# First attention unit of an attention-plus-two-MLP kernel: zero matmuls ahead, key sums tile by tile, operands prepared by other engines

### What is the reference?

```python
# q, k, v: (4, 8, 576, 64), w_phi: (64, 128)
def phi(x):
    proj = np.einsum('bhsd,df->bhsf', x, w_phi)
    proj = proj - np.max(np.abs(proj), axis=-1, keepdims=True)
    return np.concatenate([np.exp(proj), np.exp(-proj)], axis=-1)
q_p, k_p = phi(q), phi(k)
kv = np.einsum('bhsf,bhsd->bhfd', k_p, v)
z = np.sum(k_p, axis=2)
x = einsum('bhsf,bhfd->bhsd', q_p, kv) / (einsum('bhsf,bhf->bhs', q_p, z)[..., None] + 1e-6)
x = x.transpose(0, 2, 1, 3).reshape(2304, 512)
x = np.maximum(x @ w_in, 0) ** 2 @ w_out                          # 512 -> 2048 -> 512
x = (1 / (1 + np.exp(-(x @ w_gate))) * (x @ w_val)) @ w_out2      # 512 -> 1536 -> 512
```

### What was edited?

All of it lies in the first unit and ahead of it. VectorE first clears `num[:, 0]`; TensorE runs five 256-column fp32 matmuls on these zeros, and ScalarE copies one column of them, before anything has landed. The second load of `w_phi` is issued by ScalarE's queue and not by SyncE's. ScalarE, not VectorE, makes the top of `w_diag`; VectorE, not GpSimd, makes the rest of the first third of the keys. The first unit has a TensorE list of its own: both signs of the key sums of `g = 0` run tile by tile as the groups of exponentials come (`sum_first_kv`), between the projections; its values have a semaphore of their own. ScalarE copies the sums before the first query exponentials. The tops of the first two weight blocks and of the first block's sums are cast by VectorE between its shifts of the second unit's keys, not by ScalarE, and GpSimd's work beside them is put in another order.

```diff
--- before.py
+++ after.py
@@ -145,6 +145,7 @@
         first_k_landed = [sem(f"first_k_landed{i}") for i in range(CUTS)]
         q_landed = sem("q_landed")
         v_landed = [sem(f"v_landed{i}") for i in range(2)]
+        first_v_landed, warm_set = sem("first_v_landed"), sem("warm_set")
         proj_done, max_done, shift_done, k_exp_done = sem("proj_done"), sem("max_done"), sem("shift_done"), sem("k_exp_done")
         kv_done, kv_ready = sem("kv_done"), sem("kv_ready")
         q_turned, q_exp_done, num_done, den_ready = sem("q_turned"), sem("q_exp_done"), sem("num_done"), sem("den_ready")
@@ -369,21 +370,22 @@
                                                 ALU.subtract)
                 r.then_inc(x_lo, 1)
 
-            def prepare_first(g):
-                if g == 0:
-                    block_sums(0)
-                else:
-                    blocks_rest(0)
-                    sums_rest(0)
-                    block_sums(1)
-                    blocks_rest(1)
-
-            for m in range(CUTS):
+            pool.wait_ge(k_lo, 1)
+            for m in range(1, CUTS):
                 rest(True, 0, m)
             set_v_one(pool, nc.gpsimd, 1)
             for m in range(CUTS):
                 rest(False, 0, m)
-            unit(lambda keys, m: rest(keys, 1, m), prepare_first)
+            for m in range(CUTS):
+                rest(True, 1, m)
+            rest(False, 1, 0)
+            block_sums(0)
+            rest(False, 1, 1)
+            blocks_rest(0)
+            sums_rest(0)
+            block_sums(1)
+            rest(False, 1, 2)
+            blocks_rest(1)
             with pool.Fori(0, BATCHES - 1) as b:
                 unit(lambda keys, m: rest(keys, 2 * b + 2, m), lambda g: divide(2 * b, g, b, 0))
                 unit(lambda keys, m: rest(keys, 2 * b + 3, m), lambda g: divide(2 * b + 1, g, b, 1))
@@ -447,9 +449,10 @@
 
             def load_v(u, s):
                 for g in range(2):
+                    here = first_v_landed if isinstance(u, int) and u == 0 and g == 0 else v_landed[s]
                     for lo, hi, t0, t1, at in v_parts:
                         sp.dma_start(v_one[s][lo:hi, g, at:at + t1 - t0, 0:D],
-                                     v_n[u, lo:hi, g, t0:t1, :]).then_inc(v_landed[s], 16)
+                                     v_n[u, lo:hi, g, t0:t1, :]).then_inc(here, 16)
 
 
             def load_first_k(m):
@@ -507,7 +510,6 @@
                 keep_dn(0)
 
             sp.dma_start(w_diag[0:D, 0, :], w_phi).then_inc(w_phi_in, 16)
-            sp.dma_start(w_diag[D:P, 1, :], w_phi).then_inc(w_phi_in, 16)
             for m in range(1, CUTS):
                 load_first_k(m)
             load_q(0)
@@ -584,8 +586,10 @@
             def sum_kv(u, g, sign, s, landed):
                 if sign == 0:
                     pe.wait_ge(k_exp_done, KB * u + KB)
-                    if g == 0:
-                        pe.wait_ge(v_landed[s], 2 * len(v_parts) * 16 * landed)
+                    if isinstance(u, int) and u == 0:
+                        pe.wait_ge(v_landed[0], len(v_parts) * 16)
+                    elif g == 0:
+                        pe.wait_ge(v_landed[s], len(v_parts) * 16 * (2 * landed - (1 if s == 0 else 0)))
                     if g == 1 or not (isinstance(u, int) and u == 0):
                         pe.wait_ge(kv_ready, 2 * u + g)
                 mm = nc.tensor.matmul(kv_ps[:, sign, 0:2 * D + 2], k_feat[s][:, MID, g, sign],
@@ -599,6 +603,55 @@
                                               skip_group_check=True)
                 if sign == 1:
                     mm.then_inc(kv_done, 1)
+
+            def sum_first_kv(j):
+
+                pe.wait_ge(k_exp_done, j + 1)
+                if j == 0:
+                    pe.wait_ge(first_v_landed, len(v_parts) * 16)
+                for sign in range(2):
+                    for t in (0, 1) if j == 0 else (5, MID) if j == MID // 2 else range(2 * j, min(2 * j + 2, TILES)):
+                        if t == MID:
+                            mm = nc.tensor.matmul(kv_ps[:, sign, 0:2 * D + 2], k_feat[0][:, MID, 0, sign],
+                                                  v_one[0][:, 0, MID:MID + 2, :].rearrange("p e f -> p (e f)"),
+                                                  start=False, stop=False, skip_group_check=True)
+                        else:
+                            e, at = (0, t) if t < MID else (1, t + 1)
+                            mm = nc.tensor.matmul(kv_ps[:, sign, e * (D + 1):(e + 1) * (D + 1)],
+                                                  k_feat[0][:, t, 0, sign], v_one[0][:, 0, at, :],
+                                                  start=sign == 0 and t == 0, stop=t == TILES - 1, skip_group_check=True)
+                if j == KB - 1:
+                    mm.then_inc(kv_done, 1)
+
+            def first_unit(nxt):
+                for j in range(4):
+                    project(0, j, True)
+                sum_first_kv(0)
+                sum_first_kv(1)
+                project(0, 4, True)
+                project(0, 0, False)
+                sum_first_kv(2)
+                project(0, 1, False)
+                sum_first_kv(3)
+                project(0, 2, False)
+                sum_first_kv(4)
+                pe.wait_ge(ident_set, 1)
+                turn_q(0, 0)
+                project(0, 3, False)
+                project(0, 4, False)
+                turn_q(0, 1)
+                sum_kv(0, 1, 0, 0, 1)
+                nxt(0)
+                turn_q(0, 2)
+                nxt(1)
+                sum_kv(0, 1, 1, 0, 1)
+                nxt(2)
+                turn_q(0, 3)
+                weigh(0, 0, 0)
+                turn_q(0, 4)
+                nxt(3)
+                nxt(4)
+                turn_q(0, 5)
 
             def turn_q(u, j):
 
@@ -657,11 +710,12 @@
                 nxt(4)
                 turn_q(u, 5)
 
+            pe.wait_ge(warm_set, 1)
+            zeros = num[:, 0].rearrange("p r s -> p (r s)")
+            for _ in range(5):
+                nc.tensor.matmul(kv_ps[:, 0, :], zeros[:, 0:P], zeros[:, P:P + 256], start=True, stop=True)
             pe.wait_ge(w_phi_lo, 1)
-            for j in range(KB):
-                project(0, j, True)
-            pe.wait_ge(ident_set, 1)
-            unit(0, 0, 1, lambda h: None, lambda j: project(1, j, True))
+            first_unit(lambda j: project(1, j, True))
             with pe.Fori(0, BATCHES - 1) as b:
                 unit(2 * b + 1, 1, b + 1, lambda h: weigh(2 * b, h, 0), lambda j: project(2 * b + 2, j, True))
                 unit(2 * b + 2, 0, b + 2, lambda h: weigh(2 * b + 1, h, 1), lambda j: project(2 * b + 3, j, True))
@@ -798,8 +852,12 @@
                 cut(True, 0)
                 late(1)
                 cut(True, 1)
-                q_exp(u, 0)
-                copy_kv(u, 0, s)
+                if isinstance(u, int) and u == 0:
+                    copy_kv(u, 0, s)
+                    q_exp(u, 0)
+                else:
+                    q_exp(u, 0)
+                    copy_kv(u, 0, s)
                 late(2)
                 q_exp(u, 1)
                 cut(True, 2)
@@ -857,21 +915,21 @@
                     act.wait_ge(y_summed, y_before(PAIRS[0] * (t + 1)))
                 nc.scalar.copy(x_ops[:, i, 0], src).then_inc(x_hi, 1)
 
+            act.dma_start(w_diag[D:P, 1, :], w_phi).then_inc(w_phi_in, 16)
             act.dma_start(k_in[:, 0:CUT], k_t[0, :, 0:CUT]).then_inc(first_k_landed[0], 16)
+            act.wait_ge(warm_set, 1)
+            nc.scalar.copy(den[:, 0, 0, 0:1], num[:, 0, 0, 0:1])
+            act.wait_ge(diag_zero, 2)
+            act.wait_ge(w_phi_in, 32)
+            nc.scalar.copy(w_diag_split[:, 0, :], x[:, 0, 0:2 * DF]).then_inc(w_phi_hi, 1)
             for m in range(CUTS):
                 top(True, m, None)
             for j in range(KB):
                 k_exp(0, j, 0)
                 if j < CUTS:
                     top(False, j, 1)
-            def prepare_first(h):
-                if h == 2:
-                    blocks_top(0)
-                if h == 3:
-                    sums_top(0)
-                    blocks_top(1)
-
-            unit(0, 0, prepare_first, lambda j: k_exp(1, j, 1), lambda keys, m: top(keys, m, 1 if keys else 2))
+
+            unit(0, 0, lambda h: None, lambda j: k_exp(1, j, 1), lambda keys, m: top(keys, m, 1 if keys else 2))
             with act.Fori(0, BATCHES - 1) as b:
                 unit(2 * b + 1, 1, lambda h: copy_num(2 * b, h), lambda j: k_exp(2 * b + 2, j, 0),
                      lambda keys, m: top(keys, m, 2 * b + (2 if keys else 3)))
@@ -1030,16 +1088,34 @@
                 nxt(4)
                 late(1, 2)
 
+            def first_blocks_top(u):
+                dve.wait_ge(a_landed[u], 16)
+                nc.vector.tensor_copy(up_w[u][:, 0, 0:3, :], a_raw[:, u, 0:3, :]).then_inc(up_hi, 1)
+
+            def first_sums_top():
+                dve.wait_ge(s_set, 4)
```

(18 more changed lines are left out.)

### What does the profiler show before the change?

One profiled execution on the slowest core, in us unless ns is written; L12 is line 12 of the kernel. 1 busy time (PEld: TensorE's weight loads), 2 busy tenths in 40 slices (PEclk: granted clock), 3 DMA queues, 4 the chain that ended last, 5 costly groups with the idle time before them and its releaser, 6 DMA issues.

```text
span 997.4 us, 15625 instructions
## 1 busy us (share of the span) xinstructions
PE 985.5 (99%) x5728; PEld 941.1 (94%) x5728; DVE 584.9 (59%) x937; ACT 414.6 (42%) x674; POOL 544.9 (55%) x557
## 2 busy tenths in 40 slices
PE   6999999999999999999999999999999999999998
PEld 6899999989999999999999999999899999999997
DVE  5687778965445454554545456555655555555555
ACT  5877777885446333252333633333321113021110
POOL 4733333599998732545317998999921332531111
PEclk9999999999999999999999999999999999999999
DMA  7222223316779755554552635775985555665531
GB/s 206 76 80 73 82 73 120 118 65 243 271 248 354 276 193 187 202 189 160 193 186 93 268 145 232 291 285 234 349 311 199 203 228 212 222 241 213 190 117 63
DMA packets 45216, 191.77 MB, mean 192 GB/s; under 512 B 22240, under 2 KB 24288, under 8 KB 32096
## 3 DMA queue, kind: packets, MB, share of 16 engines
q1 hardware_dynamic: 45008, 190.72, 53.1%
q10 hardware_dynamic: 144, 0.20, 0.1%
HBM read 134.81 MB, written 56.10 MB: 191 GB/s over the span
## 4 chain that ended last, share of the span: by engine, by line
PE 95%; DVE 2%; ACT 1%; issue 1%; SPq 1%; DMA 0%; POOL 0%; DVEq 0%
PE y_ps L727 20%; PE ab_ps L704 16%; PE y_ps L731 15%; PE d_ps L704 13%; PE b_ps L704 9%; PE a_ps L704 6%; PE num_ps L627 6%; PE kv_ps L597 4%; PE proj_ps L578 4%; PE q_tr_ps L609 1%; DVE den L1013 1%; PE kv_ps L591 1%; DVE row_max L997 1%; SPq L451 0%; DMA a_raw<-w_in 0%
## 5 line engine op out<-in xcount | busy, mean ns | idle before, releaser
L345 POOL TENSOR_TENSOR g_split<-hid,g_split 128x384 fp32r<-128x384 f32 x168 | 166.4, 1018 | 315.0 <-ACT g_split L942 315.0
L1113 DVE TENSOR_TENSOR x<-y_ps,x 128x384 f32<-128x384 f32 (+1 forms) x258 | 155.1, 603 | 126.9 <-PE y_ps L727 81.1
L727 PE MATMUL y_ps<-g_split,dn_w 128*128 128x384 f32 x1152 | 203.3, 334 | 0.4 <-DVE x L1110 0.4
L727 PEld LDWEIGHTS y_ps<-g_split,dn_w 128*128 128x128 f32 x1152 | 199.9, 188 | 0.7 <-DVE x L1110 0.7
L704 PE MATMUL ab_ps<-x_ops,up_w 128*128 128x384 f32 x900 | 171.2, 335 | 0.0
L704 PEld LDWEIGHTS ab_ps<-x_ops,up_w 128*128 128x128 f32 x900 | 157.9, 188 | 1.2
L731 PE MATMUL y_ps<-dn_w,g_split 128*128 128x512 f32 x648 | 150.3, 390 | 0.0
L731 PEld LDWEIGHTS y_ps<-dn_w,g_split 128*128 128x128 f32 x648 | 121.2, 188 | 25.3 <-issue 0.6
L704 PE MATMUL d_ps<-x_ops,up_w 128*128 128x384 f32 x720 | 144.1, 334 | 0.0
L704 PEld LDWEIGHTS d_ps<-x_ops,up_w 128*128 128x128 f32 x720 | 126.5, 188 | 0.0
L704 PE MATMUL b_ps<-x_ops,up_w 128*128 128x384 f32 x540 | 108.1, 334 | 0.0
(11 more groups left out here) (68 smaller groups left out, 1214.7 us busy)
## 6 DMA issues: line engine op xcount, KB each, us to landing
up_w<-up_kept SPq DMA_DIRECT2D x40, 1792.0 KB, 7.3
up_kept<-up_w SPq DMA_DIRECT2D x20, 1792.0 KB, 9.5
dn_w<-dn_kept SPq DMA_DIRECT2D x28, 1024.0 KB, 4.8
dn_kept<-dn_w SPq DMA_DIRECT2D x14, 1024.0 KB, 7.0
d_raw<-w_out SPq DMA_DIRECT2D x14, 512.0 KB, 4.7
q_in<-q_t SPq DMA_DIRECT2D x8, 576.0 KB, 3.8
out<-x SPq DMA_DIRECT2D x18, 256.0 KB, 6.1
v_one<-v_n SPq DMA_DIRECT2D x32, 128.0 KB, 3.5
```

The costliest lines, as they stand in the source:

```text
L345: nc.gpsimd.tensor_tensor(g_split[:, q % 2, 1, at, :], hid[:, u % 3, at, :], g_split[:, q % 2, 0, at, :].bitcast(F32), ALU.subtract).then_ ...
L727: mm = nc.tensor.matmul(y_ps[:, o % 3, 0:HALF], dn_w[:, q % 2, wp, c, r % KC * P:(r % KC + 1) * P], g, start=c == 0 and m == 0, stop=c == ...
L1113: nc.vector.tensor_tensor(to, of, to, ALU.add).then_inc(y_summed, 1)
```

### How fast was the old version?

| | |
|---|---|
| time, median of 3 (us) | 999.44 (999.04 to 999.64) |
| the profiled execution's own time / its span (us) | 999.22 / 997.4 |
| mean granted TensorE clock | 0.998 |
| TensorE matmul busy | 985.5 us, 99% of the span |
| VectorE / ScalarE / GpSimd busy | 584.9 / 414.6 / 544.9 us |
| end of the last turn of the first unit (us from the span's start) | 34.2 |

### What was predicted before the run?

After the start the kernel was taken as bound by TensorE. VectorE's earlier finish (4.2 us) and ScalarE's casts given away (0.4 us) summed to 4.6 us, giving 994.8 us, range 992.9 to 997.6 us.

### What happened to the run time?

The edit hardly moved the run time (-0.38%).

The changed kernel takes 995.31 us (994.51 to 995.74, 5 executions) against 999.28 us (999.04 to 999.64, 5 executions) on the same chip: a ratio of 0.9962, 95% interval 0.9951 to 0.9973, so 4.0 us less. The profiled execution took 995.74 us with a span of 993.9 us, 3.5 us less than the 997.4 us before.

The account below looks back on a forecast made before the run.

Parts of the forecast that it names:

- The sum of 4.6 us: Whole kernel: 4.2 us from VectorE finishing keys and queries earlier, plus 0.4 us from casts ScalarE gives away.
- After the start TensorE is the limit, so what the first unit wins is kept: From 200 to 990 us TensorE is busy 789.39 of 790 us, so first-unit gains should stay to the end.
- The zeros move the slow matmuls into idle time: Start: zeros from about 1.5 to 5.8 us, 0.85 us each; first projection gains nothing, the next run at 0.77 us.
- VectorE paces keys and queries from 6.9 to 20.2 us, 4.2 us earlier than before: First unit: about 1.4 us a full group, 13 us in all, ending near 20.2 against 24.5; key sums fit in its shadow.
- The queries starve VectorE, which waits 1.63 and 1.64 us: Before 34.2 us: VectorE waits 1.63 and 1.64 us for projections standing behind whole key sums, counted as lost time.
- ScalarE held TensorE's turns by 0.4 us, and the casts that it gives away are worth 0.4 more: Near 32 us: ScalarE held TensorE's turns about 0.4 us; giving away 2.7 us of casts wins 0.4 us.
- The 0.50 clock of 14 to 16 us costs up to 1.7 us if it comes again: First unit, 14 to 16 us: if only the earlier half-clock stretch returns, it costs up to 1.7 us of the gain.
- VectorE's casts delay the second unit's last key shifts, and that costs nothing: Second unit: shifts delayed 2.7 us, but their exponentials are due only after a weighing and two projections; nothing counted.

### Why the prediction came out right, and where its reasons failed

The time forecast, 994.8 us with a range of 992.9 to 997.6, holds the 995.31 us measured. The sum of 4.6 us was near the 4.0 measured, but its terms were not what gave it.

The main cause: before, two things held the first unit, and the change took both away. ScalarE's list had the casts of the first weight blocks in it, which wait for the weights and for GpSimd's sums of them (a cast at 26.41 us), and everything behind them, the exponentials for TensorE's last turns, came late: the weighing after the last turn began at 34.24 us. And TensorE's list had all key projections first and no key sums between them, so that TensorE waited 2.0 us for VectorE's key shifts before 14 us. With the casts alone moved to VectorE the weighing began at 33.17 us and the kernel took 996.74 us against 998.81; with the new TensorE list alone it began at 33.80 us and the kernel, in its executions with an undisturbed clock, took as much as before; with both it began at 30.71 us and the kernel took 995.11 us against 998.81. In the profiles the list alone is worth 0.44 us, the casts alone 1.07 us (with a stretch of granted clock 0.50 in it), and both 3.53 us. Of these the list's 0.44 us are no more than weights that landed 0.44 us earlier in that execution, and up to 0.3 us of the other two come from a first projection that began at 5.2 and not 5.50 us, which these edits don't touch. The second part can be told from the first: with both, TensorE waited 0.5 us for VectorE and not 1.9 as with the casts alone, and among executions with a mean clock of 1.000 the median fell from 996.55 to 995.09 us.

Point by point:

- *After the start TensorE is the limit, so what the first unit wins is kept.* Right: 3.64 us were won at the weighing after the last turn, and the span is shorter by 3.5 us.
- *The zeros move the slow matmuls into idle time.* They do, and no gain from it shows: the changed kernel without them took 995.26 us (995.31 with them, the last turn's weighing at 30.66 against 30.60 us), and the kernel before with them alone 999.19 us against 998.60. They were to end near 5.8 us at 0.85 us each; they took 0.93 us each and end at 6.17 us, while the operands are ready at 5.35, as the run without them shows, so VectorE starts 0.42 us later (7.43 against 7.01 us); the faster projections behind win that back, and no more.
- *VectorE paces keys and queries from 6.9 to 20.2 us, 4.2 us earlier than before.* The pace was right: 7.43 to 21.03 us, against 24.5. The step that failed is the next: these microseconds were counted as won. In the run with the new list alone VectorE was done at 20.97 us, and the first unit still ended only 0.44 us earlier, for TensorE then waited 2.1 us at once for ScalarE. With ScalarE's queue out of the way, the list won what TensorE had waited for VectorE, 1.4 us of the 4.2, and the half-clock stretch where it would have come.
- *The queries starve VectorE, which waits 1.63 and 1.64 us.* These waits cost nothing by themselves: the limiting engine, TensorE, was busy without a break from 14 to 30 us. What it lost to VectorE it lost before 14 us, in the keys.
- *ScalarE held TensorE's turns by 0.4 us, and the casts that it gives away are worth 0.4 more.* This is the mis-sized term. The 0.4 us was the wait that showed in TensorE's row, with both limits in force. The chain of waits had it plainly, as it ran through ScalarE without a break from 26.41 to 33.58 us, and behind that through GpSimd, a landing and SyncE. The casts alone were worth 2.1 us (998.81 to 996.74), and they are the condition for the rest. The size hangs on the clock: among executions with a mean of 0.998, where the half-clock stretch had presumably come, the casts won about 0.8 us (medians 998.81 and 997.97, of seven and three executions), and at 1.000 about 2.2 us (998.79 and 996.55). The estimate was read from an execution of the first kind.
- *The 0.50 clock of 14 to 16 us costs up to 1.7 us if it comes again.* The size was right, the cause was taken from the wrong part. With the old list and the casts moved, executions at 1.000 took 996.45 to 996.87 us and those at 0.998 took 997.87 to 998.31, about 1.4 us more; with the old list and all the rest of the change it was 996.1 and 997.8 us. That the stretch makes this difference is inferred from the mean clocks, as only one execution of each kernel has a trace. The new list, and not the zeros, goes with a clock that stays up at this place: the profiled executions of all four kernels with it show 1.00 from 14 to 16 us and those of all four with the old one 0.50. With list and casts together none of 29 executions had a mean of 0.998, though two of them, of the kernel without the other parts, had 0.995 and 0.996 and took 1001.40 and 1004.82 us. The list alone doesn't guard the clock: ten of its twelve executions had 0.998 or less. Before the change the stretch cost less: executions at 0.998 and at 1.000 took 998.8 and 998.4 us on one chip and 998.8 us both on another. That fits ScalarE being behind in any case.
- *VectorE's casts delay the second unit's last key shifts, and that costs nothing.* Right, by a small margin: the casts took 3.15 us and not 2.7, the last shift ends at 32.64 us, its exponentials at 33.59, and the key sums that need them start at 33.87.
- Early tables, the second queue for `w_phi` and operands by other engines are not to be seen in the medians: list and casts without them gave the whole gain. Whether they have to do with the two long executions of that kernel (two of 12, against none of 17 with them) is open. Each by itself wasn't tried.

### What carries over to other kernels?

When two engines can each end a stage, read the chain of waits all the way back before pricing a fix for one: a wait of 0.4 us in the limiting engine's row can be the tip of a chain that is full for 7 us. An instruction that waits for a late transfer in an in-order list delays all that stands behind it, so work for a later stage belongs on an engine with slack, behind what the present stage needs. Two such fixes are not to be added up, and trying each alone and both together shows it at once. Waits of an engine that isn't the limit, like VectorE's for the queries here, are not a loss of themselves; look for the places where the limiting engine itself stands still. The other way to break this chain, loading the weights ahead of the values in SyncE's list, wasn't tried.

### What did the runs show of the hardware?

At the start the profile's granted clock reads 1.00 while matmuls run at half the speed: six 128x256 projections take 1.64 to 1.66 us as the first work of TensorE and 0.76 us later. Behind the zeros they take 0.73 to 1.24 us. The Trainium skill (TensorE: Matmul & The Clock Gate, What's actually happening) says that the default is the throttled state and that activity releases it. These durations agree; the clock column here doesn't show it.

The stretch at 0.50 (1.2 GHz) came after a part in which TensorE stood still in between. From 10 to 12 and from 12 to 14 us it was busy 1.11 and 1.20 us in the kernel before, and between 1.21 and 1.51 us in the three other kernels with the old list. In the changed kernel it was busy 1.68 and 2.00 us there and the clock stayed at 1.00. The same page (HAM oscillation) says that waits for transfers between bursts of matmuls bring the throttled clock back. Here the waits were for VectorE, in two of the four kernels one also for GpSimd, none was longer than 0.9 us, and in kind these traces agree. The trace of the kernel with the new list alone doesn't: TensorE was busy 1.87 of 4 us from 22 to 26 us, and its clock stayed at 1.00 to 34 us. By the mean clocks the stretch comes in only some executions of one and the same kernel, so one profile doesn't settle it.

VectorE's casts of the weights vary beside a busy GpSimd. Timeline of the changed kernel:

```profile
25.50 0.55 DVE L1093 CAST up_w<-a_raw 128x768 fp32r<-128x768 f32 x1
27.87 1.51 DVE L1097 CAST up_w<-s_raw 128x1024 fp32r<-128x1024 f32 x1
29.30 1.09 DVE L1093 CAST up_w<-a_raw 128x768 fp32r<-128x768 f32 x1
```

The same 768-column cast takes 0.55 us or 1.09 us, with GpSimd busy beside both. What differs is which engine began first. The cast at 25.50 us began 0.07 us ahead of a 256-column sum on GpSimd, and that sum took 1.07 us, where the three before it took 0.73. In the kernel with nothing but the new list and the moved casts the same sum began first, at 25.55 us, and took 0.74 us; the cast began at 25.61 and took 1.09. The Trainium skill (SBUF — State Buffer, SBUF: two separate sides) says that VectorE in some modes and GpSimd share a port pair, which the one that starts first holds for its whole instruction. This pair of traces agrees with it; no run here took GpSimd's work away to show it alone.
